# Weight sums of the second layer at steps 14 to 50, with their loads and stores still on the sync queue

### What is the reference?

```python
q.shape == k.shape == v.shape == (4, 8, 576, 64)    # window of 64 keys, causal
attn = softmax(mask(q @ k^T / 8)) @ v
x = attn.transpose(0, 2, 1, 3).reshape(2304, 512)
# layer 1: w_gate, w_val (512, 1536), w_out (1536, 512)
x = (sigmoid(x @ w_gate) * (x @ w_val)) @ w_out
# layer 2: w_a, w_b (512, 1536), w_out (1536, 512)
out = ((x @ w_a) * (x @ w_b)) @ w_out
```

### What does the change do?

The list of steps that make a unit moves: before 2, 4, 6, 10, 12, 14, 18, 20, 22, 26, 28, 30, 34, 36, 38, 42, 44, 46; after 14, 16, 18, 20, 22 and then 26 to 50 by twos. The loads of the first two units are issued in the iterations 8 and 9 of SP's loop, not ahead of it.

```diff
-PREP_STEPS = [s for s in range(2, 4 * STEPS, 2) if s % 8 != 0]
+PREP_STEPS = [s for s in range(STEPS + 2, 4 * STEPS + 4, 2) if s != 2 * STEPS]
...
             load_group(sp, 1, 0, k_blocks, k)
-            load_weights(0)
-            load_weights(1)
             for s in range(CHUNKS * STEPS):
...
                     load_group(sp, i // BATCH_DOUBLES + 1, i % 2, to, source)
+                if s in (STEPS - 4, STEPS - 3):
+                    load_weights(s - STEPS + 4)
                 t = prep_at(s - 1)
                 if t is not None:
                     store_weights(t)
```

### What did one profiled run look like?

The page is one execution under the profiler, slowest core; times in us unless marked ns, Lnnn a source line. Parts: engine busy times, 40 slices in busy tenths (PEclk is TensorE's granted clock), DMA queues, the critical chain, the costliest instruction groups (busy, mean ns, idle before and its releaser), DMA issues.

```text
span 969.5 us, 17002 instructions
## 1 busy us (share of the span) xinstructions
PE 921.8 (95%) x6089; PEld 852.0 (88%) x6089; DVE 653.9 (67%) x1332; ACT 473.2 (49%) x968; POOL 188.7 (19%) x270
## 2 busy tenths in 40 slices
PE   8997986799969999899999999999999999999998
PEld 7997875588758788688899999999999999999998
DVE  7677875467757875865667747585766857664757
ACT  7866655456546665653334434424335425243332
POOL 4332332133332322434523100000000000000000
PEclk9998997799999999999999999999999999999999
DMA  9997768947698973884685287766796677767663
GB/s 214 260 258 252 214 195 210 257 139 228 196 248 188 317 243 89 267 294 144 220 338 176 71 296 280 269 230 241 255 384 249 228 256 272 282 247 265 249 243 130
DMA packets 185442, 227.68 MB, mean 235 GB/s; under 512 B 112144, under 2 KB 140048, under 8 KB 183056
## 3 DMA queue, kind: packets, MB, share of 16 engines
q1 hardware_dynamic: 164960, 173.97, 55.8%
q0 software_dynamic: 15200, 50.34, 16.0%
q10 hardware_dynamic: 5200, 2.30, 1.0%
HBM read 178.78 MB, written 42.47 MB: 228 GB/s over the span
## 4 chain that ended last, share of the span: by engine, by line
PE 81%; SPq 9%; issue 4%; DVE 2%; ACT 2%; DMA 1%; ACTq 1%; POOL 0%; DVEq 0%; POOLq 0%
PE ps L916 14%; PE ps L914 14%; PE ps L915 14%; PE ps L771 12%; PE ps L772 12%; PE ps L773 12%; SPq L524 4%; SPq L548 2%; PE ps L766 2%; PE ps L720 1%; SPq L556 1%; SPq L576 1%; DMA blocks_t<-blocked 1%; ACT p_out L1075 1%; ACTq L556 1%
## 5 line engine op out<-in xcount | busy, mean ns | idle before, releaser
L771 PE MATMUL ps<-x_hi,gv_hi 128*128 128x512 f32 (+2 forms) x488 | 179.2, 367 | 1.9 <-issue 1.4
L773 PE MATMUL ps<-x_hi,gv_lo 128*128 128x512 f32 (+2 forms) x488 | 178.0, 365 | 0.0
L772 PE MATMUL ps<-x_lo,gv_hi 128*128 128x512 f32 (+2 forms) x488 | 178.0, 365 | 0.0
L914 PE MATMUL ps<-xc,wc 128*128 128x384 f32 x504 | 170.2, 338 | 0.0
L915 PE MATMUL ps<-xc,wc 128*128 128x384 f32 x504 | 170.2, 338 | 0.0
L916 PE MATMUL ps<-xc,wc 128*128 128x384 f32 x504 | 170.2, 338 | 0.0
L1463 DVE TENSOR_TENSOR tt<-ps,tt 128x384 f32<-128x384 f32 x108 | 59.1, 556 | 83.5 <-PE ps L916 83.1
L257 POOL DMA_DIRECT2D w_raw<-in_moe_w_gate x60 | 45.8, 763 | 341.7 <-DVE wo_lo L1352 335.9
L916 PE MATMUL ps<-wc,hc_lo 128*128 128x256 f32 x378 | 106.9, 283 | 0.0
L914 PE MATMUL ps<-wc,hc_hi 128*128 128x256 f32 x378 | 106.9, 283 | 0.0
L915 PE MATMUL ps<-wc,hc_hi 128*128 128x256 f32 x378 | 106.9, 283 | 0.0
(11 more groups left out here) (120 smaller groups left out, 1663.6 us busy)
## 6 DMA issues: line engine op xcount, KB each, us to landing
wc<-wprep SPq DMA_DIRECT2D x54, 1024.0 KB, 7.0
wc<-wprep SPq DMA_DIRECT2D x54, 768.0 KB, 5.7
wprep<-p_out SPq DMA_DIRECT2D x18, 1792.0 KB, 6.9
w_raw<-in_moe_w_gate POOLq DMA_DIRECT2D x60, 256.0 KB, 3.9
w_raw<-in_moe_w_val POOLq DMA_DIRECT2D x60, 256.0 KB, 4.5
w_raw<-in_moe_w_out POOLq DMA_DIRECT2D x60, 256.0 KB, 4.8
v_nat<-in_v SPq DMA_DIRECT2D x40, 128.0 KB, 5.3
xr<-x_dram SPq DMA_DIRECT2D x3, 1536.0 KB, 9.3
```

The source lines that it names most:

```text
L771: pe.matmul(dst, w_h, m_h, start=first, stop=False)
L772: pe.matmul(dst, w_h, m_l, start=False, stop=False)
L773: return pe.matmul(dst, w_l, m_h, start=False, stop=last)
L914: pe.matmul(dst, s_h, m_h, start=opens, stop=False, skip_group_check=True)
```

### What were the times without the change?

| | before |
|---|---|
| median of 3 executions (lowest, highest) | 971.12 us (968.6, 971.51) |
| the profiled execution's own time / its span | 971.29 us / 969.5 us |
| PE, DVE, ACT, POOL busy | 95%, 67%, 49%, 19% of the span |
| mean granted TensorE clock | 0.979 of full speed |
| store of a unit (L583), 18 of | 1792 KB, 6.9 us from issue to landing |
| copy to the high part (L1075), 18 of | 1694 ns, first at 50.4, last at 482.0 us |
| subtraction for the low part (L1378), 18 of | 2026 ns, first at 52.6, last at 486.1 us |

### What was predicted before the run?

The prediction took PE as the bound wherever it is fed, but unfed from 50 to 200 us, where the chain runs through the sync queue. Sum: 971 - 20 + 2 = 953 us, 8 times in 10 between 940 and 965.

### Did it help?

New time over old: 0.9846, so faster.

The kernel takes 954.81 us after the change (median of 4 executions, 951.77 to 956.4), against 971.14 us before (median of 4 beside it): a ratio of 0.9846, 95% interval 0.9829 to 0.9863, so 16.3 us less. The profiled execution has a span of 954.6 us.

The account below looks back on a forecast made before the run.

Parts of the forecast that it names:

- the early gain: From 50 to 200 us, where PE is not fed: 20 us come back of the 38 us lost.
- the cost of the late units: Units coming back at steps 16, 32, 40, 48 and 50, where PE is full or has slack: 2 us, DMA share included.
- The rival that the stretch is bound by the q, k and v transfers themselves: Early stretch: nothing comes back, five added units put copy and subtraction into the chain; 980 us; chance of slower 0.07.
- the sync queue's order: From 50 to 200 us: a unit's loads stand ahead of q and k loads and block transfers releasing the attention matmuls.
- the sum's main term: From 50 to 200 us: the change takes six units and eight loads off the stretch, giving back 20 us.
- 13 of the 38 lost us: Steps 12 to 15: 13.2 us stay lost, as from 250 to 300 us with the same q and k loads.
- the other 25: Rest of the 38 us lost from 50 to 200 us: DVE and first-chunk latency keep about 5, 20 come back.

### Why was the prediction right, and where it was not?

The time, the direction and the range were right: 953 us forecast, 954.81 measured, in a range of 940 to 965. Two of the reasons were not as I had put them, and that the sum came so close is in part luck: the early gain was 21.3 us where I had 20, the cost of the late units 5.0 to 6.4 us where I had 2. The rival that the stretch is bound by the q, k and v transfers themselves, so that nothing comes back, is out with that early gain.

**Where the gain comes from.** The main cause is that the change takes the bytes of the early weight units out of the stretch in which q and k for the next batch are loaded and blocks of softmax weights are moved between partitions. Left at their old steps but cut from 128 to 8 partitions (stores of 1.8 MB of four units, loads of six), with every wait, issue and computation kept (a unit's issues last 2.8 us on SP then, not 4.7), they let the kernel run in 956.43 us instead of 969.14: 12.7 us, against 16.3 us for the whole change. From the attention matmuls of step 12 to those of step 16 it takes 58.0 us before, 46.0 us so, and 41.9 us after the change. Since the change also pays for its late units and that run does not, the fairer share is that of the early gain: at the attention matmuls of step 18 that run leads by 14.1 us, the change by 21.3. Of the other 7 us, 4 are there by step 12 (the change leads by 4.4 us, that run, which leaves the units of steps 2 and 4 whole, by 0.3); what part of the 7 is waits, issues or work is not told apart.

**The step that failed: the sync queue's order.** I had read the chain of waits as bound by SP: a unit's loads stand ahead of the q and k loads and of the block transfers that PE waits for. They do, and the trace even shows SP waiting 8.2 us for a unit's low part. But with these transfers issued from GpSimd, and SP free of them, the kernel took 976.68 us against 969.39, not less; SP's second group of q loads then took 12.52 us to issue where it takes 5.62 us after the change, and GpSimd issued a unit's 1.8 MB store and four loads in its first 3.5 us. Adding SP's waits to that run cost only 3.4 us, hardly clear of the noise. So the queue that carries a unit mattered less than the bytes that it carries; I had named those, but only as going along with the loads. The Trainium skill, page "DMA: Bandwidth & Descriptors", section "Issuing engines are not separate DMA queues", says that transfers of all issuing engines run on the same 16 DMA engines and that issuing from several "will only save the time on the sequencer it takes to initiate the DMA". This case agrees, and more: the gain from another issuer was none, 7.3 us were lost. Since GpSimd's stores also landed later (9.3 us, 6.9 on SP), part of that loss may be its queue's own.

**Work on ACT and DVE** was not in the sum's main term, and it is the smaller part: with the copies and subtractions of four early units cut to a fourteenth, 4.0 us came back (965.18 us against 969.14) of the 15 that they last. PE's wait ahead of step 14 nearly went with them, but 12.0 us were then lost ahead of step 16, where a unit's bytes still passed.

**How much comes back, by place.** The 20 us that I expected early were 21.3 us by step 18 (attention matmuls at 206.62 us before, 185.32 after), but from other places. I left 13 of the 38 lost us at steps 12 to 15, as at the q and k loads from 250 to 300 us, and counted on 20 of the other 25. The stretch from step 12 to 16 alone gave 16.1 us, and PE waits under 1 us ahead of the attention matmuls of steps 14 and 16 now; it takes 41.9 us, where the same work from step 18 to 22, without such a wait, takes 36.4, so 5.5 us are lost there and not 13. The steps ahead of it gave only 4.4 us (attention matmuls of step 12 at 127.80 before, 123.44 after), though the windows from 50 to 150 us had 16 us lost.

**The price of the late units was mis-sized.** I took 2 us for the units at steps 16, 32, 40, 48 and 50. In the profiled executions the lead falls from 21.3 us at step 18 to 20.6 at step 34, 18.3 at step 36, 17.6 at step 40 and 14.9 us at the end: 6.4 us. The kernel's own profiled execution was the longest of its four; against the 16.3 us of the medians it is 5.0. Among PE's waits up to 560 us two rows on DVE grew with the change (total us, times, longest; before, gv_lo was no such row and h_lo 0.5 us):

```profile
PE ps L771 <- DVE gv_lo L1336: 2.5, 1, 2.5
PE ps L771 <- DVE h_lo L1365: 2.1, 3, 0.9
```

The 2.5 us fall near 508 us, in the last, narrow chunk. ACT makes the high part that this gv_lo needs, and just ahead of that it had stood waiting for a load of the first layer's result:

```profile
506.79 0.84 ACT L1085 CAST xc<-xr 128x768 fp32r<-128x768 f32 x1 [6.30 <-DMA xr<-x_dram]
```

That load (issued at 497.73 us) waits for the store of the result; SP had issued this at 487.65 us, right behind the 1.8 MB store of the unit of step 48 (487.21 us), and waited 9.7 us for it, where it waited 5.6 before. That the late units are the cause is backed by the run with small early transfers and its other units at their old steps: it led by 14.1 us at step 18 (192.53 us) and by 15.3 at the end of its span (954.2), losing nothing on the way. Which of the five costs how much was not tried.

### What carries over to other kernels?

When a chain of waits runs through a queue's issues, ask whether the queue is slow because of what stands in front, or because the transfers are: compare how long the same issues take in a quiet stretch (4.47 us for eight q loads) and in the crowded one (9.53 to 12.52 us). If they stretch, another queue need not help (here it cost 7.3 us); move the bytes to a time when PE doesn't wait for other transfers. Price what is moved at its new place too, above all in stretches with short steps: here a quarter to a third of the early gain went there. What is left to gain looks like the same collision from 250 to 300 us, where 12.9 us are still lost: behind a unit's store and loads (244.75 us) eight q loads take 10.66 us to issue, and PE then waits 8.78 us at 269.76 us. No run moved that unit alone.

### What I had not expected of the hardware

- The loads weigh more than their bytes. Cutting 6.7 MB of stores gave 5.4 us; cutting 2.9 MB of loads (of six units, not four) on top gave another 7.3 us (963.76 to 956.43); loads alone were not cut, so part of it may come only with the stores gone. A store writes 14 KB in one piece per partition, the loads read rows of 512 bytes; whether it is the piece size or the time SP needs to issue them was not told apart.
- One issue on SP can take far longer than its 0.5 us: up to 3.71 us for a q load in the crowded stretch before, and 5.62 us with the units on GpSimd. What stands behind it in SP's order starts that much later.
- A wait of 8.6 us on SP can be nearly free: with it kept and only the bytes gone, step 14 followed step 12 by 24.3 us, after the change by 23.3 us. It is not free beside the bytes: with them kept and the wait 2.9 us shorter, step 14 followed by 23.7 us, where it took 30.8 before.
